# Attention's lead-in in front of two MLPs: products with v and the memory matrix in full float32

## The diff under test

In the lead-in, for pairs 0 to 3 (pair 4 keeps the parts, since the main loop takes it over), the products with M and v take full float32 operands: M and v as they were loaded, and one plain copy of each turned tile. There are no remainders of the turned tiles, of phi, of M or of v. v and M get double buffers of their own. The copies out of PSUM are shared: ScalarE takes phi, the odd head's five tiles and the even head's tiles 0 and 3; VectorE the even head's tiles 1, 2 and 4. The head's output is now whole in its half of the PSUM rows, so x's high part and remainder are taken directly from PSUM. q and k of odd heads land in a buffer of their own, `qk_first`, and head 1's are loaded at once. The lead-in's loop is written out, the order of operations on each engine is changed, and the first MLP weight blocks are cut within the half-steps instead of between pairs.

```diff
+    pt_first = sb("pt_first", [P, QT, S], F32)
+    m_first = [sb(f"m_first{j}", [P, P], F32) for j in two]
+    v_first = [sb(f"v_first{j}", [P, QT, P], F32) for j in two]
+    qk_first = sb("qk_first", [P, 2, S], F32)
+    phit_first = sb("phit_first", [P, S], F32)
+    pt_even = sb("pt_even", [P, QT, S], F32)
...
             load_qk(0)
             sp.dma_start(beta_b[:, :], beta.partition_broadcast(P)).then_inc(ld_beta, DMA)
+            load_qk(1)
             sp.wait_ge(init, N_INIT)
             load_phi(0)
-            load_m(0)
-            sp.wait_ge(q_ready, 1)
-            sp.wait_ge(k_ready, 1)
-            load_qk(1)
-            load_tiles(v_st, v_n, 0, ld_v)
+            load_tiles(v_first[0], v_n, 0, ld_v_first[0])
...
@@ TensorE @@
+            def times_mem_first(n, odd):
...
+                for a, b in ((0, P), (P, S)):
+                    last = mm(head_out(a, b), m_first[odd][:, :], phit_first[:, a:b], True, False)
+                last.then_inc(mem_done, 1)
+
+            def times_v_first(n, odd, tiles):
+                pt = pt_first if odd else pt_even
...
+                for k in tiles:
+                    rows = slice(0, qrows[k])
+                    for a, b in ((0, P), (P, S)) if k == 0 else ((k * P, S),):
+                        last = mm(head_out(a, b), v_first[n % 2][rows, k, :], pt[rows, k, a:b], False, k == QT - 1)
...
@@ ScalarE @@
+            def x_high(n, p):
+                act.wait_ge(pv_done, 2 * n + p + 1)
+                act.activation(x_hi[own(p), n, :], head_out(0, S)[own(p), :], ACT.Copy).then_inc(xl_done, 1)
...
@@ VectorE @@
+            def move_tile(n, i):
...
+                dve.tensor_copy(pt_even[:, 0:i + 1, i * P:i * P + rows], src).then_inc(moved_dve, 1)
+
+            def x_rest(n, p):
+                dve.wait_ge(xl_done, 2 * n + p + 1)
+                dve.tensor_tensor(x_lo[own(p), n, :], head_out(0, S)[own(p), :], x_hi[own(p), n, :].bitcast(F32),
+                                  ALU.subtract).then_inc(x_done, 1)
...
@@ TensorE @@
+            def lead(n, p):
+                scores(n, p, 1)
                 if p == 0:
-                    scores(n, p, 1)
+                    scores(n, p, 2)
+                    memory()
+                    scores(n, p, 3)
+                    scores(n, p, 4)
+                    v_tiles(0)
+                    turned_tile(0)
+                    v_tiles(1)
+                    turned_tile(1)
+                    v_tiles(2)
+                    v_tiles(3, 4)
+                    turned_tile(2)
+                    scores(n + p, o, 0)
+                    turned_tile(3)
+                    turned_tile(4)
...
```

More of the change, by code:

```diff
@@ L173, in sem @@
             return ctx.enter_context(nc.semaphore(name))
+        ld_qk_first = sem("ld_qk_first")
+        ld_v_first = [sem(f"ld_v_first{j}") for j in two]
+        ld_m_first = [sem(f"ld_m_first{j}") for j in two]
+        moved_act, moved_dve = sem("moved_act"), sem("moved_dve")
         ld_qk, ld_v, ld_phi, ld_m, ld_beta = [sem(x) for x in ("ld_qk", "ld_v", "ld_phi", "ld_m", "ld_beta")]
-        init, y_zero = sem("init"), sem("y_zero")
+        init, y_zero, m_zero = sem("init"), sem("y_zero"), sem("m_zero")
         g_e, g_1, g_r, gates = sem("g_e"), sem("g_1"), sem("g_r"), sem("gates")
@@ L241, in attention_and_mlps, with by_act, by_dve, first_block @@
                ((("old", 4),), (("phi", 0),), (("head", 0), ("phi", 1)), (("head", 1),), (("head", 2), ("head", 3)))
[L242 to L246, removed]
+        FIRST = LAG - 1
+        def by_act(n, piece):
+            return 9 * n + 1 + ("phi0", "E0", "phi1", "E3", "O0", "O1", "O2", "O3", "O4").index(piece)
+        def by_dve(n, piece):
+            return 3 * n + 1 + ("E1", "E2", "E4").index(piece)
+        def first_block(n, p):
+            k = 2 * n + p - 1
+            return k if 0 <= k < GV else None
+        def qk_home(u):
+            return qk_first if isinstance(u, int) and u % 2 and u < 2 * FIRST + 2 else qk_st
         CUT = ((((0, 6),), ((0, 7), (0, 8)), (), ((1, 0), (1, 1)), ()),
                ((), ((1, 2), (1, 3)), (), ((1, 4), (1, 5)), ()))
-        ZERO_Y = ((0, 0), (0, 1), (1, 0), (1, 1))
-        def walk(eng, lead, step, first_cuts):
+        ZERO_Y = ((0, 0), (0, 0), (0, 1), (1, 0))
+        def walk(eng, lead, step):
             def both(n, old, turn, score, r, b, q, cut=None):
[L260 to L263, removed]
                 step(n, 0, old, turn[0], score, r, b, q, cut)
@@ L271, in quarter @@
                 both(0, False, (False, False), False, r, B - 1, q)
[L273 to L280, removed]
+            for n in range(LAG):
+                lead(n, 0)
+                lead(n, 1)
             whole = (n_pairs - LAG) // QPB
@@ L388, in step, with load_m_first @@
                     load_m(n + 1)
[L390 to L394, removed]
+            def load_m_first(n, j):
+                sp.dma_start(m_first[j][own(j), own(j)],
+                             mem[n:n + 1, own(j), :].rearrange("a r c -> (a r) c")).then_inc(ld_m_first[j], DMA)
+            def lead(n, p):
+                u = 2 * n + p
+                if p == 0 and n == FIRST:
+                    load_tiles(v_st, v_n, n, ld_v)
+                    load_m(n)
+                elif p == 0 and n >= 1:
+                    if n >= 2:
+                        ready(pv_done, 2 * (n - 1))
+                    load_tiles(v_first[n % 2], v_n, n, ld_v_first[n % 2])
+                if p == 1:
+                    ready(phizd, n + 1)
+                    load_phi(n + 1)
+                past = u + 2 if u == 2 * FIRST + 1 else u + 1
+                ready(q_ready, past)
+                ready(k_ready, past)
+                load_qk(u + 2)
+                if 1 <= n < FIRST:
+                    ready(mem_done, 2 * (n - 1) + p + 1)
+                    load_m_first(n, p)
+                if n == FIRST and p == 1:
+                    ready(m_ready, 2 * (n + 1))
+                    load_m(n + 1)
+                k = first_block(n, p)
+                if k is not None:
                     stage_block(0, 0, k + NST)
@@ L398, in _ @@
             sp.dma_start(beta_b[:, :], beta.partition_broadcast(P)).then_inc(ld_beta, DMA)
+            load_qk(1)
             sp.wait_ge(init, N_INIT)
             load_phi(0)
-            load_m(0)
-            sp.wait_ge(q_ready, 1)
-            sp.wait_ge(k_ready, 1)
-            load_qk(1)
-            load_tiles(v_st, v_n, 0, ld_v)
+            load_tiles(v_first[0], v_n, 0, ld_v_first[0])
+            for j in two:
+                load_m_first(0, j)
             for k in range(NST):
                 stage_block(0, 0, k)
-            walk(sp, lead, step, first_cuts)
+            walk(sp, lead, step)
             n = n_pairs * BLK
@@ L466, in low_ws, with scaled_by_rows @@
                             low_w(r + ahead, k)
[L468 to L471, removed]
+            def scaled_by_rows(u, o, tiles=range(QT)):
+                if tiles[0] == 0:
+                    pool.wait_ge(rinved, u)
+                    settled(pool, settled_pool)
+                for i in tiles:
                     t = prob[o][:, p_off[i]:p_off[i] + width[i]]
@@ L477, in phi_by_z, with lead @@
                 pool.tensor_tensor(q_exp[:, :, :], phi[:, :, :], z_b[:, :].unsqueeze(1).broadcast_to([P, QT, P]), ALU.mult).then_inc(phizd, 1)
[L479 to L482, removed]
+            def lead(n, p):
+                u, turn = 2 * n + p, n >= 1 or p == 1
+                cut_k(n + p, 1 - p)
                 if p == 0:
+                    if turn:
+                        scaled_by_rows(u, 1, range(3))
                     phi_by_z(n)
-                cut_k(n + p, 1 - p)
+                    if turn:
+                        scaled_by_rows(u, 1, range(3, QT))
+                else:
+                    scaled_by_rows(u, 0)
+                k = first_block(n, p)
+                if k is not None:
+                    low_w(0, k)
                 for x, at in enumerate(ZERO_Y):
-                    if isinstance(n, int) and (n, p) == at:
+                    if (n, p) == at:
                         pool.memset(Y[:, :, x * S:(x + 1) * S], 0.0).then_inc(y_zero, 1)
+                if (n, p) == (0, 0):
+                    for j in two:
+                        pool.memset(m_hl[j][:, :].bitcast(F32), 0.0).then_inc(m_zero, 1)
+                if n == FIRST and p == 1:
+                    cut_v(n, 0)
             def step(n, p, old, turn, scoring, r, b, q, cut):
@@ L499, in step @@
                 low_ws(r, p)
-            def first_cuts(f):
-                for k in (2 * f, 2 * f + 1):
-                    low_w(0, k)
             cut_k(0, 0)
-            walk(pool, lead, step, first_cuts)
+            walk(pool, lead, step)
             n = n_pairs * BLK
@@ L664, in out_units_alone, with lead @@
                     out_products(r, j, True, range(FQ))
-            def lead(n, p, old, turn, q, cut):
+            def lead(n, p):
```

(125 more changed lines are left out.)

173 lines of the change are left out of this document (96 added, 77 removed).

## The computation

```
scores = q @ k.T / 8, causal mask;  a = softmax(scores);  local = a @ v
q_p = phi(q) = where(q > 0, q, exp(q) - 1) + 1
mem_out = (q_p @ M_prev) / (q_p @ z_prev + 1e-6)
g = sigmoid(beta per head);  attn = g * mem_out + (1 - g) * local
x = heads side by side, (2304, 512)
y = (sigmoid(x @ w_gate) * (x @ w_val)) @ w_out          # d_ff 1536
h = y @ w_in;  out = (h * relu6(h + 3) / 6) @ w_out2     # d_ff 2048
```

## Where the time went without the edit

| | |
|---|---|
| time, median of 3 | 1181.92 us (1181.59 to 1184.48) |
| the profiled execution: its own time | 1180.46 us |
| the profiled execution: its span in the trace | 1178.6 us |
| busy over the span: PE, DVE, ACT, POOL | 1108.2, 604.0, 570.8, 508.1 us |
| first product of the gated MLP starts | 133.8 us |

### Its profile

The page is one execution under the profiler, slowest core; times in us unless marked ns, Lnnn a source line. Parts: engine busy times, 40 slices in busy tenths (PEclk is TensorE's granted clock), DMA queues, the critical chain, the costliest instruction groups (busy, mean ns, idle before and its releaser), DMA issues.

```text
span 1178.6 us, 22267 instructions
## 1 busy us (share of the span) xinstructions
PE 1108.2 (94%) x6928; PEld 1036.0 (88%) x6928; DVE 604.0 (51%) x1356; ACT 570.8 (48%) x1287; POOL 508.1 (43%) x532
## 2 busy tenths in 40 slices
PE   4776899999899999899999999989999999999998
PEld 3565799999899999899999999989999989999997
DVE  5788676666676676776664333342323232232321
ACT  4666567667567667667655333222323223232322
POOL 6777565756565756656654344796000000000000
PEclk9877899999999999999999999999999999999999
DMA  5333343333253343343322232342000000000000
GB/s 141 85 92 81 75 107 104 87 107 95 59 130 100 90 109 89 94 109 87 93 55 72 72 84 85 103 124 70 27 0 27 0 1 27 0 27 0 27 0 27
DMA packets 100130, 81.36 MB, mean 69 GB/s; under 512 B 7664, under 2 KB 85488, under 8 KB 100080
## 3 DMA queue, kind: packets, MB, share of 16 engines
q1 hardware_dynamic: 100080, 80.77, 25.4%
HBM read 76.03 MB, written 4.72 MB: 69 GB/s over the span
## 4 chain that ended last, share of the span: by engine, by line
PE 81%; issue 5%; DVE 4%; DMA 3%; POOL 2%; ACT 2%; SPq 1%; DVEq 0%; ACTq 0%; POOLq 0%
PE ps L534 77%; PE ps L570 3%; DMA stage<-w_val 3%; DVE q_s L996 1%; PE ps L582 1%; SPq L343 1%; ACT prob L839 1%; DVE Y L1204 1%; POOL prob L473 1%; ACT pt_hi L812 1%; DVE prob L1078 1%; POOL WG L460 0%; POOL k_lo L445 0%; DMA qk_st<-qk_t 0%; POOL q_exp L477 0%
## 5 line engine op out<-in xcount | busy, mean ns | idle before, releaser
L534 PE MATMUL ps<-x_hi,WG 128*128 128x288 f32 x1536 | 327.1, 299 | 10.7 <-DVE Y L1204 8.9
L534 PEld LDWEIGHTS ps<-x_hi,WG 128*128 128x128 f32 x1536 | 253.3, 189 | 15.1 <-DVE pt_lo L1026 6.8
L534 PE MATMUL ps<-x_lo,WG 128*128 128x288 f32 x768 | 227.3, 296 | 0.0
L534 PE MATMUL ps<-c_hi,W 128*128 128x384 f32 x768 | 212.1, 339 | 3.2 <-DVE c_lo L1216 3.1
L460 POOL TENSOR_TENSOR WG<-stage,WG 128x512 fp32r<-128x512 f32 x96 | 128.3, 1355 | 130.7 <-ACT WG L823 130.7
L534 PE MATMUL ps<-W,g_hi 128*128 128x512 f32 x576 | 179.0, 391 | 0.0
L534 PE MATMUL ps<-h_hi,WO 128*128 128x288 f32 x768 | 166.2, 299 | 5.6 <-DVE Y L1204 5.6
L1221 DVE SCALAR_TENSOR_TENSOR g_raw<-g_raw,ps 128x384 f32<-128x384 f32 x96 | 53.2, 555 | 222.7 <-ACT g_raw L973 222.7
L473 POOL TENSOR_SCALAR prob<-prob,rscale 128x128 f32<-128x128 f32 (+4 forms) x160 | 108.0, 693 | 104.7 <-DVE rscale L1038 104.7
L973 ACT ACTIVATE g_raw<-ps 128x384 f32<-128x384 f32 x96 | 47.3, 492 | 211.6 <-PE ps L534 211.6
L534 PEld LDWEIGHTS ps<-c_hi,W 128*128 128x128 f32 x768 | 141.2, 189 | 7.8 <-DVE c_lo L1216 4.1
(11 more groups left out here) (93 smaller groups left out, 1893.7 us busy)
## 6 DMA issues: line engine op xcount, KB each, us to landing
qk_st<-qk_t SPq DMA_DIRECT2D x64, 288.0 KB, 4.1
stage<-w_out SPq DMA_DIRECT2D x64, 256.0 KB, 2.7
stage<-w_gate SPq DMA_DIRECT2D x48, 256.0 KB, 3.2
stage<-w_val SPq DMA_DIRECT2D x48, 256.0 KB, 3.0
out<-y_out SPq DMA_DIRECT2D x6, 768.0 KB, 3.5
qn_st<-q_n SPq DMA_DIRECT2D x16, 256.0 KB, 3.2
v_st<-v_n SPq DMA_DIRECT2D x16, 256.0 KB, 2.6
stage<-w_in SPq DMA_DIRECT2D x16, 256.0 KB, 2.7
```

Source lines behind the costliest of these rows:

```text
L534: return pe.matmul(o, l, r, start=start, stop=stop, skip_group_check=True)
```

## A guess before measuring

The prediction took VectorE to bound the lead-in, then TensorE after the change; 16 us from three periods, about 5 at the start and 2 to 3 at the end made 24 us less: 1158 us, 80% between 1146 and 1172.

## Timing with the edit

New time over old: 0.9827, so faster.

The changed kernel takes 1161.58 us (median of four, 1160.18 to 1164.51) against 1181.85 us before (median of four, 1181.59 to 1184.48). The ratio is 0.9827, 95% interval 0.9803 to 0.985: 20 us faster.

A forecast was written before the change was run, and what follows sets the result against it.

The forecast's parts named there:

- VectorE sets the pace of the lead-in: Lead-in: VectorE busy 21 to 22 us of a pair's 23 to 25 us, TensorE only 18 us, so VectorE bounds it.
- the buffer for the start alone: Start of the lead-in: second head's q and k load issued at once from its own buffer, saving about 5 us.
- 16 us from the periods: Lead-in: three periods of a pair of heads save about 5.5 us each, 16 us.
- VectorE falls to 14.5 us a pair: Lead-in: 8.3 us a pair of remainders go, about 1.4 us of copies return, leaving VectorE some 14.5 us.
- The three plain copies that came back: Lead-in, VectorE: three plain copies a pair come back, at about 1.4 us.
- TensorE pays 2 to 3 us a pair for the full float32 products: Lead-in: full float32 products give TensorE a guessed 2 to 3 us more work a pair.
- as much as the two products, or twice that: Lead-in, TensorE: one full float32 product can cost as much as the two it replaces, or twice that.
- TensorE then sets the pace: Lead-in after the change: TensorE bounds a pair at 18 to 20 us by work and waits, with more clock granted.
- The sum: Whole lead-in: savings in the periods, at the start and at the end add up to 24 us less.
- end of the lead-in: Last piece of the lead-in: 2 to 3 us saved, since x is already cut.
- the stage behind: After the lead-in: TensorE busy nearly all the time and nothing differs, so no change in time there.
- The way to the other side: Lead-in: slow full float32 products in the serial chain, a pair 26 us or more, 1188 us; slower given 0.07.

## Afterwards

### Why the prediction was right, and what its account left out

**Main cause.** The lead-in was held by three things of nearly the same length, and the change took all three away: VectorE's remainders, the way of q and k through one buffer with GpSimd's cut of k behind its other work, and MLP weight blocks cut in twos between the pairs of heads. VectorE's share is the largest: with work of about its old size put back into VectorE's queue, the changed kernel took 1175.3 us in place of 1161.6, 13 us of the 20 gone by the ratios, and its lead-in 130.4 us in place of 109.9, against 133.8 before. (This is rather too much than too little: the work put back had two inputs in SBUF and so also waited for GpSimd and held it up.) One buffer put back alone made the lead-in 118.7 us long, the gathered blocks alone 119.0 us; each cost 4 us by the ratios. But with the remainders narrowed to 8 columns alone in the kernel before (VectorE 18.2 us a pair, where the change has 16.0) only 5 us came (1178.2 against 1183.2 us), because GpSimd's cut of k and the load behind it then held a pair at 22.2 us. The buffer with k cut first gave 7 us alone and 11 us together with the remainders; with the weight blocks spread as well it was 15 us. The last 5 us are what the rest of the change gives (the rest of VectorE's work, the order on TensorE, ScalarE and VectorE, fewer copies, no cut of v, the products themselves), and they were not taken apart further. The parts put back add up to about the 20 us by the ratios but to 38 us of lead-in where the change gave 23.9, so they do not simply add.

**That VectorE sets the pace of the lead-in, at 21 to 22 of 23 to 25 us a pair.** Right about the largest part, incomplete as an account. A busy share of 90% does not say that the other engines could go faster. With VectorE at 18.2 us a pair and all else as before, the period fell by 1 us only, to 22.2 us. The prediction booked the buffer for the start alone and the spreading of the weight blocks for nothing. Its 16 us from the periods needed both: the three periods took 58.6 us in the changed kernel and 75.4 before, but 63.8 with the one buffer put back and 65.9 with the weight blocks gathered again.

**That VectorE falls to 14.5 us a pair.** It fell to 16.0. The three plain copies that came back cost 1.5 us, for a predicted 1.4. But the removed rows had been summed by their records' durations, and records of one engine overlap at their ends: in the three periods before, VectorE's rows sum to 72.8 us in 65.0 us of busy time. And the cut of the odd heads' q got longer, to 1.94 us where all heads' had been 0.95 us in the mean, beside a GpSimd instruction (last section). Some of what was booked as removed work was such waiting too: a 64x64 remainder of the memory matrix took 0.21 to 0.22 us while GpSimd wrote zeros, and 1.47 us beside its subtractions.

**That TensorE pays 2 to 3 us a pair for the full float32 products.** About right as work, but it was no cost in time: in the kernel before, with these products alone, the time did not change (ratio 1.0001, 0.9987 to 1.0015). TensorE's busy time over the three periods grew there only from 55.0 to 57.3 us of 75, and its granted clock was 0.86 for 0.76. In the changed kernel it is 53.2 us, at 0.94; longer products and a higher clock about cancel. The guess of "as much as the two products, or twice that" held: two tiles of 448 and 320 columns took 1.39 us as full products and 0.90 us as pairs, both at the full granted clock. An estimate from these two for the 4352 columns of a pair of heads is 2.8 us more at that clock.

**That TensorE then sets the pace, at 18 to 20 us a pair, with more clock.** Right: 18.7, 19.9 and 20.1 us, TensorE busy for 18.2 of the last two, clock 0.91 to 1.00 for 0.73 to 0.78. It does not do so alone: it waits 1.6 to 1.9 us a pair for x's remainder, which stands last in a row of VectorE instructions.

**The sum.** Periods 16.7 us for a predicted 16, start 6.8 for 5, end of the lead-in 0.4 for 2 to 3: 23.9 us for 24. That the sum fits to 0.1 us is luck: the start was booked too low and the end too high by about the same. The buffer's own part of the start was well sized, since with the one buffer put back the product with M for the odd head of the first pair came 4.7 us later (43.10 for 38.37 us). The forecast 1158 us was 3.6 us low because of the stage behind, of which it said that nothing differs. There, 3.7 us went back. Of these, 2.8 us lie around the end of the first MLP quarter: a weight block's load took 6.05 us in the profiled execution, 4.57 us before; TensorE stood idle for 2.4 us instead of 0.9, and then had a granted clock of 0.86 where it had kept the full one, so that the same stretch of products took 10.7 us for 9.4. These are the two kernels' windows over that stretch, after first:

```profile
154.00:156.70 2.70, 0.33 (x3) 0.13 (x2) 1.79 (x4) 1.76 (x5) 1.17 (x1) 0.91 0.16 16
156.70:167.40 10.70, 10.70 (x68) 10.61 (x69) 4.46 (x14) 5.21 (x12) 6.49 (x10) 0.86 0.17 52
```

```profile
179.30:188.70 9.40, 9.40 (x68) 9.31 (x69) 4.50 (x13) 5.12 (x13) 6.15 (x9) 1.00 0.10 32
```

Whether this belongs to the change is open. The stage behind the lead-in took between 1041.4 and 1048.6 us in the eleven traces of this study, and 1048.6 us in a kernel that differed from the one before only in TensorE's products. It varies by more than what was lost. (The load's landing and the clock were seen in one execution of each kernel.)

**The way to the other side**, 26 us a pair through slow products in the serial chain, did not come: with the full products alone in the kernel before the time stayed as it was, and with all of the change a pair took at most 20.1 us.

### What to carry to other kernels

When one engine is busy for nine tenths of a period, look for the second and third limit before booking its removed work in full: follow the buffer that is reused (who frees it, what stands in front of that instruction in its queue, when its load comes back), and look which periods are longer than their neighbours. Here the remainders narrowed alone gave 5 us and the buffer alone 7, and the spread cuts 4 on top of these, where all together with the rest gave 20. Test from both sides: what a limit costs when it alone is put back into the fast kernel (4, 4 and up to 13 us here) tells more of its weight than what its removal alone gives in the slow one. Replacing several products of cut operands by one full float32 product is worth trying where TensorE has waits and the engines that cut and subtract have none. And read the longest instructions of a busy engine next to its neighbour's queue, since its busy time can hold waits.

### What the hardware showed

**Some VectorE instructions wait for the GpSimd instruction beside them to end.** VectorE's cut of q (64x576, two inputs in SBUF) took between 0.76 and 1.94 us in the two kernels' lead-ins. In the changed kernel, start us, us, engine and line, VectorE first and then GpSimd:

```profile
70.98 1.94 DVE L1118 SCALAR_TENSOR_TENSOR q_s<-qk_first,q_s 64x576 fp32r<-64x576 f32 x1
...
74.48 0.99 DVE L1172 TENSOR_SCALAR znorm_e<-znorm 128x10 f32<-128x10 f32 x1
```

```profile
70.76 1.54 POOL L524 TENSOR_TENSOR q_exp<-phi,z_b 128x640 f32<-128x640 f32 x1
...
74.18 1.27 POOL L506 TENSOR_TENSOR WG<-stage,WG 128x512 fp32r<-128x512 f32 x1
```

The cut ends at 72.92 us, 0.62 us after GpSimd's `tensor_tensor` (72.30). At 62.63 us the same instruction took 1.18 us and ended 0.61 us after another such one; in all eleven traces 266 of these cuts began beside a GpSimd `tensor_tensor`, and each ended 0.61 to 0.62 us after it. GpSimd's `tensor_scalar`, which has one input, holds it up in the same way. In the kernel before, VectorE first:

```profile
14.29 1.18 DVE L996 SCALAR_TENSOR_TENSOR q_s<-qk_st,q_s 64x576 fp32r<-64x576 f32 x1 [1.06 <-ACT q_s L793]
```

```profile
14.20 0.67 POOL L443 TENSOR_SCALAR k_hi<-qk_st 128x576 fp32r<-128x576 f32 x1
```

The cut ends at 15.47 us, 0.61 us after 14.87. With GpSimd idle it took 0.75 to 0.76 us (18 cuts). The ten-element addition at 74.48 us took 0.99 us and ended at 75.47, with GpSimd's instruction (75.45); in the kernel before one took 2.38 us, from 40.70 to 43.08, and ended with a GpSimd `memset` (43.05), and with GpSimd idle it takes 0.17 us. Instructions with one input in PSUM did not wait: the sums and remainders of x (`x_new` and `x_lo`, 64x576, one input in PSUM) took 0.74 to 0.76 us in all 352 cases of the eleven traces, 273 of them begun beside a GpSimd instruction. The Trainium skill says, in "GPSIMD Engine Reference", section "1. Specifications", that GpSimd shares its SBUF interfaces with VectorE, with contention from VectorE instructions that have two SBUF inputs or run in a two-port mode. By that rule, the trace agrees for the instructions with two SBUF inputs; whether the ten-element addition runs in a two-port mode, no run here shows. How long the wait is, these rows show: up to the end of GpSimd's instruction. So the place of an instruction in GpSimd's queue matters to VectorE: in the changed kernel the cut of the odd heads' q begins just behind GpSimd's phi times z and took 1935 ns in the mean of three, that of the even heads 896 ns.

**A full float32 product stands in the trace as two records.** In the first line below x4 are two instructions of the program, the tiles of 448 and 320 columns (start us, us, engine, line, the first one's names; changed kernel):

```profile
62.94 1.56 PE L589 MATMUL ps<-pt_first,v_first 128*128 128x448 f32 x4
64.33 0.38 PE L630 MATMUL ps<-ident,prob 128*128 128x128 f32 x2
```

TensorE went on to the next instruction after 1.39 us, at the full granted clock (2.4 GHz): 1.8 ns a column. The Trainium skill gives four passes for true FP32 in "FP8 and Floating Point Precision", section "TensorE Precision Notes"; an estimate from that page, 768 columns times four at 2.4 GHz, is 1.28 us, so the trace agrees within a tenth. Pairs of float32r products took 0.90 us for the same columns in the kernel before, also at the full clock: the full product costs one and a half times the pair, not twice.
